# Blocked delta-rule kernel: both steps' triangular solves issued head by head in turn, the second step's results on the neighbouring quarter of TensorE's columns

### What is the reference?

```python
for t in range(S):
    kt, vt, bt = (k_n[:, :, t], v[:, :, t], beta[:, :, t, None])
    y[:, :, t] = np.einsum('bhd,bhde->bhe', q[:, :, t], state)
    v_old = np.einsum('bhde,bhd->bhe', state, kt)
    state = state + bt[:, :, :, None] * np.einsum('bhd,bhe->bhde', kt, vt - v_old)
...
h = x @ w_in                       # 3072 x 384 by 384 x 2048
x = (h * (1.0 / (1.0 + np.exp(-h)))) @ w_out
...
y[mask] = gate_w[mask, None] * (np.maximum(xc[mask] @ w1[e], 0.0) @ w2[e])   # 8 experts, top 1
```

### Which lines change?

`solve` on TensorE now issues for both steps of a pair at once. It first waits for all that either step needs (both steps' scaled values, both right-hand sides, both PSUM tiles free), and then goes through the heads with u = 0 and u = 1 in turn. For all pairs but the first, the matmul of u = 1 takes the same 32 rows of the array but the neighbouring 32 columns (`q ^ 1`), so its result lies on other partitions of `s_ps[1]`, and ScalarE's copy reads it there. The first pair keeps the same columns for both.

```diff
+        def solved_rows(p, u, hp, b):
+            q = b ^ hp ^ (u if p else 0)
+            return slice(Q * q, Q * q + Q)
...
             def solve(t, b):
                 u, p = t % 2, t // 2
+                if u:
+                    return
                 if b == 0:
-                    pe.wait_ge(kv_scaled, t + 1)
+                    pe.wait_ge(kv_scaled, t + 2)
                     pe.wait_ge(xt_blk_ready, t // 4 + 1)
...
-                if b or not starts_row(t):
-                    pe.wait_ge(r_ready[u], r_count(t, b))
-                after(pe, u_copied[u], 4 * p + b)
-                given = rest_sb[u] if b or not starts_row(t) else kv_t[t % NB][:, 1, :]
+                for u in range(2):
+                    if b or not starts_row(t):
+                        pe.wait_ge(r_ready[u], r_count(t, b))
+                    after(pe, u_copied[u], 4 * p + b)
                 for h in HEADS:
                     rows = block_rows(h, b)
-                    last = m(s_ps[u][rows, head_cols(h)], xt_blk[rows, lane(t, h), :], given[rows, head_cols(h)],
-                             start=True, stop=True)
-                last.then_inc(x_done[u], 1)
+                    for u in range(2):
+                        given = rest_sb[u] if b or not starts_row(t) else kv_t[(t + u) % NB][:, 1, :]
+                        last = m(s_ps[u][solved_rows(p, u, h // 2, b), head_cols(h)], xt_blk[rows, lane(t + u, h), :], given[rows, head_cols(h)],
+                                 start=True, stop=True)
+                        if h == HEADS[-1]:
+                            last.then_inc(x_done[u], 1)
...
-                    last = cp(u_sb[u][rows, cols], s_ps[u][rows, cols])
+                    last = cp(u_sb[u][rows, cols], s_ps[u][solved_rows(p, u, hp, b), cols])
```

### What did one profiled run look like?

One profiled execution on the slowest core, in us unless ns is written; L12 is line 12 of the kernel. 1 busy time (PEld: TensorE's weight loads), 2 busy tenths in 40 slices (PEclk: granted clock), 3 DMA queues, 4 the chain that ended last, 5 costly groups with the idle time before them and its releaser, 6 DMA issues.

```text
span 808.0 us, 28760 instructions
## 1 busy us (share of the span) xinstructions
PE 777.4 (96%) x12073; PEld 711.0 (88%) x12073; DVE 567.0 (70%) x1503; ACT 360.1 (45%) x1024; POOL 114.2 (14%) x287
## 2 busy tenths in 40 slices
PE   5978999999999999999999999999999999999996
PEld 3547888999899999899999999999999989999996
DVE  7889888777577786778777687644424477777762
ACT  3734433534335343443434535253443545565551
POOL 1000000001020010101002010010102144444443
PEclk9989999999999999999999999999999999999999
DMA  8762021222301223112220111211005437666600
GB/s 278 241 231 73 24 74 48 88 68 68 100 23 68 70 66 100 42 67 74 68 94 23 67 48 52 83 42 48 22 29 190 132 118 221 222 216 207 208 30 32
DMA packets 48094, 79.83 MB, mean 99 GB/s; under 512 B 5840, under 2 KB 35498, under 8 KB 47968
## 3 DMA queue, kind: packets, MB, share of 16 engines
q1 hardware_dynamic: 44544, 73.07, 27.6%
q0 software_dynamic: 3424, 4.93, 2.0%
HBM read 67.05 MB, written 13.19 MB: 99 GB/s over the span
## 4 chain that ended last, share of the span: by engine, by line
PE 70%; issue 10%; DVE 7%; DMA 6%; POOL 5%; ACT 1%; POOLq 1%; SPq 0%; DVEq 0%; ACTq 0%
PE psum L1059 9%; PE psum L1035 9%; PE psum L1061 8%; PE psum L1060 8%; PE psum L1036 8%; PE psum L1037 8%; DMA out<-kv_t,ids_all 5%; PE psum L940 3%; PE psum L898 3%; DVE bp L1397 3%; PE psum L1008 2%; PE psum L954 2%; PE psum L918 2%; POOL idle L697 2%; PE psum L864 2%
## 5 line engine op out<-in xcount | busy, mean ns | idle before, releaser
L1035 PE MATMUL psum<-xt_hi,w_hi 128*128 128x256 f32 x768 | 225.0, 293 | 3.1 <-DVE xt_lo L1458 1.7
L1036 PE MATMUL psum<-xt_lo,w_hi 128*128 128x256 f32 x768 | 216.8, 282 | 0.0
L1037 PE MATMUL psum<-xt_hi,w_lo 128*128 128x256 f32 x768 | 216.6, 282 | 0.0
L1211 ACT ACTIVATE h_raw<-psum 128x256 f32<-128x256 f32 x192 | 73.7, 384 | 318.6 <-PE psum L1037 317.1
L1463 DVE TENSOR_TENSOR h_lo<-h_raw,h_hi 128x256 fp32r<-128x256 f32 x192 | 81.2, 423 | 154.9 <-ACT h_hi L1212 154.1
L1035 PEld LDWEIGHTS psum<-xt_hi,w_hi 128*128 128x128 f32 x768 | 144.5, 188 | 10.4 <-issue 2.2
L1037 PEld LDWEIGHTS psum<-xt_hi,w_lo 128*128 128x128 f32 x768 | 145.6, 190 | 0.0
L1036 PEld LDWEIGHTS psum<-xt_lo,w_hi 128*128 128x128 f32 x768 | 145.0, 189 | 0.0
L1059 PE MATMUL psum<-w_hi,h_hi 128*128 128x394 f32 x384 | 138.3, 360 | 0.8 <-DVE h_lo L1463 0.8
L1061 PE MATMUL psum<-w_hi,h_lo 128*128 128x394 f32 x384 | 131.1, 341 | 0.0
L1060 PE MATMUL psum<-w_lo,h_hi 128*128 128x394 f32 x384 | 131.0, 341 | 0.0
(11 more groups left out here) (188 smaller groups left out, 1097.3 us busy)
## 6 DMA issues: line engine op xcount, KB each, us to landing
kq_t<-kq SPq DMA_DIRECT2D x24, 512.0 KB, 3.3
bp<-moe_w SPq DMA_DIRECT2D x24, 512.0 KB, 4.8
kv_t<-kv SPq DMA_DIRECT2D x24, 384.0 KB, 3.1
bp<-moe_w SPq DMA_DIRECT2D x24, 384.0 KB, 4.1
kd<-kq SPq DMA_DIRECT2D x20, 256.0 KB, 3.4
x_table<-x_sb SPq DMA_DIRECT2D x13, 392.0 KB, 3.5
out<-x_sb SPq DMA_DIRECT2D x12, 384.0 KB, 3.7
dg<-moe_w SPq DMA_DIRECT2D x8, 384.0 KB, 3.8
```

The source lines that it names most:

```text
L1035: m(out, hi, x_hi, start=first, stop=False)
L1036: m(out, hi, x_lo, start=False, stop=False)
L1037: return m(out, lo, x_hi, start=False, stop=last)
L1211: a_.activation(h_raw[i % 2][:, :], up_ps[i % 2][:, 0:G2], ACT.Silu)
```

### How fast was the old version?

| what | value |
|---|---|
| median of 3 runs | 812.88 us (810.77 to 813.17) |
| span of the profiled execution | 808.0 us |
| TensorE busy, page's share | 777.4 us, 96% |
| VectorE busy | 567.0 us, 70% |
| ScalarE busy | 360.1 us, 45% |
| solve passes on TensorE (line 940) | 1472 on `rest_sb`, 64 on `kv_t` |
| first and last of them start at | 53.0 and 597.3 us |

### What happened to the run time?

Faster: a run takes 1.0% less time than it did.

The changed kernel took 803.3 us (median of 4 runs, 802.39 to 804.93) against 813.02 us for the kernel before on the same chip (810.77 to 813.54). The ratio is 0.9895 with a 95% interval of 0.9878 to 0.9913: 7.1 to 9.9 us faster, about 8.5 (the two medians differ by 9.7). The profiled execution's span went from 808.0 to 801.1 us, 6.9 us less.

A forecast was written before the change was run, and what follows sets the result against it. TensorE was taken as the bound, with each pair's solve holding it. 44 solves saving 0.07 to 0.13 us each give 3.0 to 5.9 us; less a few tenths, 3.6 us was taken: 809.3 us, range 805.6 to 813.3.

The forecast's parts named there:

- The direction and the place: Where the change acts TensorE is the bound, busy 96% of the span; faster by over 0.3% was given 0.55.
- the pace that eight tiles allow: Solve of a pair: eight tiles in turn should approach the issue's pace, 2.2 to 4.3 ns less for each of 31 gaps.
- the carry: As many passes of 48 columns over four column quarters, stretching over 0.55 us; read as 11 ns a gap.
- the diagonal blocks: 64 passes alternating rows and columns over eight tiles in 0.76 us; read as 8.9 ns a gap.
- The saving for a solve: 31 times 2.2 to 4.3 ns, 0.07 to 0.13 us for each of 44 solves, 3.0 to 5.9 us in all.
- The pace of the old solve: One pair's solve stretches over 0.61 us; less 0.20 us for the last pass, 31 gaps of 13.2 ns.
- the lower end of the saving: 31 gaps times 2.2 ns, 0.07 us for each of 44 solves, 3.0 us in all.
- The reasoning on the tiles: Solve: the issue allows a faster pace than four diagonal tiles give, and eight in turn should approach it.
- Sharing of rows and columns: Neither should forbid the faster pace: state products at about 24 ns a pass and the gram's 32 in 0.67 us overlap.
- The rival case: Tiles sharing rows or columns hold each other up: 17 ns pace, 44 times 0.12 us added, 818 us; slower: 0.12.
- The first step's later end: Should cost nothing, as ScalarE is at the hidden layer until 307.79 and copies from 307.82.
- The joint waits: Together with the first pair, both steps on one tile, they give back a few tenths; 3.6 us taken as the gain.

### Why was the prediction wrong?

**The direction and the place were right.** The prediction took the dense stretches as bound by TensorE and each solve as time that TensorE holds. Between the first matmul of the dense layer and the last solve the time fell from 526.85 to 519.36 us, 7.49 us, while the same 1408 solve passes kept TensorE busy for 17.59 us instead of 25.47.

**The main cause.** The 32 passes of a pair's solve now spread over eight tiles of the array with 4 passes each, instead of four tiles with 8 each, and both steps' waits stand ahead of all of them, so both steps run side by side. That cut a solve from 0.58 to 0.40 us on average (26 of the 44 from 0.54). Each half alone brings nothing that can be measured: joint waits and alternation on the old columns gave a ratio to before of 0.9986 (0.9967 to 1.0005), the new columns with each step waiting for itself 0.9995 (0.9978 to 1.0011). In the first of these every solve took 0.58 us, in the second 0.50 to 0.83 us, by the number of wait instructions between the steps. With the two together but all of the first step's matmuls ahead of the second's the kernel took 0.9911 of before and a solve 0.43 us, so the head by head order that names the change is not what makes it fast.

**The step that failed: the pace that eight tiles allow.** The prediction took 13.2 ns a pass for the old solve and 11 to 8.9 ns for the new one, from the carry, a group of as many passes over four column quarters, and from the diagonal blocks' 64 passes over eight tiles in 0.76 us. The saving for a solve was so put at 0.07 to 0.13 us; it measured 0.18 (7.88 us over 44). The changed solve's 31 gaps share 0.40 less 0.20 us, 6.5 ns a pass, well under the 8.9. That 8.9 ns was a mean over a fast and a slow part, and the trace of the kernel before could show it. The timeline of its diagonal blocks, in a window that ends 0.16 us after they start:

```profile
302.04 0.35 PE L864 MATMUL psum<-kd 64*32 64x32 f32 x31
```

31 passes had begun after 0.16 us, 5.3 ns a pass; the other 33 took the remaining 0.40 us to the last start (0.76 less 0.20, less 0.16), 12 ns each on average, with a pause of 0.07 us at the start of it. A solve has 32 passes, about as many as the fast part, and its 6.5 ns lie nearer to that part's pace than to the mean. What slows the rest was not tried.

**The pace of the old solve was read from a row that is not typical.** The solve that was read took 0.61 us, and so did 12 of the 44; 26 took 0.54 us, which is (0.54 less 0.20)/31 or 11 ns a pass, and the mean of 0.58 us gives 12.2. So the old solve on its four tiles mostly kept the pace of the carry, and the difference of 2.2 ns between the two, from which the lower end of the saving came, told nothing of the tiles. By the mean, 12.2 less 6.5 ns over 31 gaps is the 0.18 us that was measured.

**The waits between the two steps were taken as free.** The prediction counted the joint waits as a small cost alone. In the kernel before a solve took 0.54 us with one wait instruction of TensorE between the steps, 0.61 with two and 0.72 to 0.83 with three. What the 44 solves took beyond 0.54 us each adds up to about 1.6 us (25.47 less 44 times 0.543), and in the changed kernel none of it is left. What the joint waits would give on the old columns with the old order was not run.

**The reasoning on the tiles.** The prediction said that eight tiles in turn would approach the issue's pace. Closer is that each tile works through its own passes and the busiest one sets the time: 8 passes in 0.58 less 0.20, 0.38 us, and 4 in 0.20 us, 47 to 50 ns for each. With the second step's columns moved for only half of its heads, which leaves two of six tiles with 8 passes, a solve took 0.58 us and the kernel 1.0005 of before (0.9987 to 1.0023). That account would have priced the change from the kernel before alone: half of the mean, 0.58 less 0.20, is 0.19 us a solve, an estimate of 8.3 us over 44 where 7.88 were measured. It leaves out the waits, so part of the agreement is luck. The Trainium skill, in TensorEngine Tiling (Array Packing), section Key Properties, says that tiles operate independently and that different ones can load weights and multiply in parallel. By that sentence the load of each tile is what to count, and the six-tile run agrees (0.58 us with 8 passes on two of the tiles).

**Sharing of rows and columns.** The prediction argued from the state products and the gram that column quarters on the same rows, and rows on the same column quarter, don't hold each other up. Two orders over the same eight tiles, one with neighbours on the same rows and one without, both gave 0.40 us. The rival case, in which tiles that share rows or columns hold each other up and the kernel takes 818 us, did not occur.

**The first step's later end.** In the changed kernel the first step's result is complete only near the end of the joint solve. It was said to cost nothing, and ScalarE's first copy starts 0.79 us after the solve's start, against 0.80 before.

**The joint waits.** A few tenths of a microsecond were set aside for them and for the first pair. The first pair's stretch grew from 17.45 to 18.64 us. It has little else for TensorE to do, and there a wait for both steps is paid in full. VectorE's two right-hand sides and the second solve, in the kernel before:

```profile
56.74 1.02 DVE L1434 TENSOR_TENSOR rest_sb<-kv_t,psum 128x384 f32<-128x384 f32 x2 [0.82 <-PE psum L954]
57.36 0.85 PEld L940 LDWEIGHTS psum<-rest_sb,xt_blk 32*32 32x32 f32 x32 [0.62 <-issue]
```

And in the changed kernel:

```profile
56.64 1.02 DVE L1446 TENSOR_TENSOR rest_sb<-kv_t,psum 128x384 f32<-128x384 f32 x2 [0.82 <-PE psum L966]
57.88 0.73 PEld L951 LDWEIGHTS psum<-rest_sb,xt_blk 32*32 32x32 f32 x32 [1.24 <-issue]
```

The solve starts 1.24 us after VectorE begins, not 0.62, since it waits for the second subtraction too. The granted clock in that stretch was lower as well, 0.73 against 0.80 on average. It stood near its lower level, 1.2 GHz, from 58 to 61 us in both kernels (0.55 before, 0.50 changed), and from 61 to 64 us it was at 2.4 GHz before (1.00) and still mostly at 1.2 GHz in the changed one (0.61). Two other kernels part the two causes: with the first pair of the changed kernel and a clock of 0.81 the stretch was 18.31 us, and with the first pair's solves put back as they were and a clock of 0.72 it was 18.15 us (that kernel took 805.0 us, no less than the changed one). So each of the two alone costs 0.7 to 0.9 us in these single profiles, and together they cost little more. This loss has the opposite sign of the miss and is about a sixth of the gain.

### What carries over to other kernels?

Before pricing small matmuls that share the array, count the passes on each tile and look for the busiest; adding tiles while one keeps its load gives nothing. Here two independent groups overlapped well only with no wait between them, so moving the waits ahead and moving the columns had to be done together, and where the engine has nothing else to do the joint wait costs its full length. A mean pace over a long group of small instructions can hide a fast first part, which windows cut inside the group show. And one row of a timeline may not stand for all its kind: the solve read for the prediction took 0.61 us, the most common one 0.54, so read several and take the mean.

### What did the runs show of the hardware that was not expected?

- **Waits separate tiles that are otherwise free.** With the same tiles and the same order of issue, a solve took 0.50 us with one wait instruction between the steps, 0.61 with two, 0.72 and more with three, and 0.43 when all waits stood ahead of both steps. In a solve with two of them 16 passes had begun 0.22 us after its start, against 30 with the waits ahead. Yet hardly any of these waits was for something unfinished: between 70 and 597 us the kernel before has 1.1 us of idle time, in 4 places, in which a solve waited for VectorE, and VectorE's right-hand sides for both steps were ready at least 0.9 us before every one of the 44 solves. So even a wait that is already met kept the passes behind it from running fully beside those ahead. How it does so was not measured.
- **Passes don't wait in line behind a busy tile.** With both steps on the same columns the program gives each tile 4 passes in a row, and each takes about 47 ns of its tile (8 passes on each tile in 0.38 us). Had each pass kept all later ones from starting, at most 5 could have begun in the first 0.18 us. The row in a window that ends there holds 15:

```profile
309.72 0.38 PE L951 MATMUL psum<-rest_sb,xt_blk 32*32 32x48 f32 x15
```

- **A long group of small matmuls had two paces:** 31 of the diagonal blocks' passes began in 0.16 us, and the other 33 took 0.40 us.
